# First MLP's down-product with the tokens of g standing in TensorE and y turned by VectorE

## The diff under test

In the down-product the tokens of g now stand (128 at a time, three groups) and all 512 output features of the chunk's weights move. y gathers in three banks (GROUPS = 3, QUADS = 4), tokens by features. All products with g's high part come first and wait for it alone; those with the low part follow behind a wait of their own. The fourth bank now alternates with h_ps for the up-product. At a tile's end VectorE transposes the three banks in blocks of 32x32 into SBUF, and 16 stores put the blocks in their places in DRAM, in runs of 32 floats. ScalarE no longer copies or stores y. The second MLP loads y in runs of 128 floats.

```diff
-        y_stage = at("y_stage", YS, [P, KT, TOK])
+        y_stage = at("y_stage", YS, [P, GROUPS, MODEL])
...
-        def up_bank(first_tile, j):
-            if first_tile:
-                return h_ps if j else acc[3]
-            return pt_ps if j % 2 else h_ps
+        def up_bank(j):
+            return acc[3] if j % 2 else h_ps
...
-            def store_y(t):
-                sp.wait_ge(y_act_done, t + 1)
-                sp.wait_ge(y_dve_done, t + 1)
-                sp.dma_start(y_dram[:, :, bass.ds(t * TOK, TOK)], y_stage[:, :, :]).then_inc(y_stored, 16)
+            def store_y(t, q):
+                rows = y_stage[CHUNK * q:CHUNK * (q + 1)].rearrange("p g (k m b) -> p m g k b", m=QUADS, b=CHUNK)
+                for m in range(QUADS):
+                    sp.dma_start(y_dram[CHUNK * m:CHUNK * (m + 1), bass.ds(t * GROUPS, GROUPS), :,
+                                        CHUNK * q:CHUNK * (q + 1)], rows[:, m]).then_inc(y_stored, 16)
             with sp.Fori(1, TILES - 2) as t:
-                store_y(t - 1)
+                sp.wait_ge(y_turned, t * GROUPS)
                 for c in range(HEADS):
+                    if c < QUADS:
+                        store_y(t - 1, c)
                     load_unit((t + 1) * HEADS + (c + 4), c % 2)
...
             def down(t, j, first_tile):
                 n = t * CH1 + j
-                pe.wait_ge(g_lo_done, n + 1)
+                pe.wait_ge(g_hi_done, n + 1)
                 if first_tile:
                     pe.wait_ge(w_lo_done, 2 * j + 2)
-                elif j == 0:
-                    pe.wait_ge(y_act_done, t)
-                    pe.wait_ge(y_dve_done, t)
                 w = slot(2 * j + 1)
-                for f in range(KT):
-                    c = slice(f * P, (f + 1) * P)
-                    last = three(acc[f][:, 0:TOK], w[:, 0, c], w[:, 1, c], g_hi[:, j % 2], g_lo[:, j % 2],
-                                 j == 0, j == CH1 - 1)
+                for i in range(GROUPS):
+                    if j == 0 and not first_tile:
+                        pe.wait_ge(y_turned, t * GROUPS - (GROUPS - 1 - i))
+                    m = slice(i * P, (i + 1) * P)
+                    nc.tensor.matmul(acc[i][:, :], g_hi[:, j % 2, m], w[:, 0], start=j == 0, stop=False)
+                    nc.tensor.matmul(acc[i][:, :], g_hi[:, j % 2, m], w[:, 1], start=False, stop=False)
+                pe.wait_ge(g_lo_done, n + 1)
+                for i in range(GROUPS):
+                    m = slice(i * P, (i + 1) * P)
+                    last = nc.tensor.matmul(acc[i][:, :], g_lo[:, j % 2, m], w[:, 0], start=False, stop=j == CH1 - 1)
                 last.then_inc(down_done, 1)
...
@@ scalar @@
-            def empty_y(t): ...            # two copies, y_stage[:, 0] and [:, 1]
@@ vector @@
             def empty_y(t):
                 dve.wait_ge(down_done, (t + 1) * CH1)
-                if not isinstance(t, int) or t >= 1:
-                    dve.wait_ge(y_stored, t * 16)
-                nc.vector.tensor_copy(y_stage[:, 2], acc[2][:, 0:TOK])
-                nc.vector.tensor_copy(y_stage[:, 3], acc[3][:, 0:TOK]).then_inc(y_dve_done, 1)
+                if t >= 1:
+                    dve.wait_ge(y_stored, t * Y_STORES)
+                for i in range(GROUPS):
+                    nc.vector.transpose(y_stage[:, i], acc[i][:, :]).then_inc(y_turned, 1)
```

More of the change, by code:

```diff
@@ L67 @@
 HALF = TOK // 2
+GROUPS = TOK // P
+QUADS = P // CHUNK
+Y_STORES = 16 * QUADS * QUADS
 V_SLOTS = 4
@@ L239, in attention_mlp_kernel @@
         down_done = sem("down_done")
-        y_act_done = sem("y_act_done")
-        y_dve_done = sem("y_dve_done")
+        y_turned = sem("y_turned")
         y_stored = sem("y_stored")
@@ L544, in _, with y_rows @@
                         load_w(n + W_STAGE + W_MORE)
-            def store_y(t):
-                sp.wait_ge(y_act_done, t + 1)
-                sp.wait_ge(y_dve_done, t + 1)
-                sp.dma_start(y_dram[:, :, bass.ds(t * TOK, TOK)], y_stage[:, :, :]).then_inc(y_stored, 16)
+            def store_y(t, q):
[3 more added lines that the diff above has]
+                                        CHUNK * q:CHUNK * (q + 1)], rows[:, m]).then_inc(y_stored, 16)
             with sp.Fori(1, TILES - 2) as t:
-                store_y(t - 1)
+                sp.wait_ge(y_turned, t * GROUPS)
                 for c in range(HEADS):
+                    if c < QUADS:
+                        store_y(t - 1, c)
                     load_unit((t + 1) * HEADS + (c + 4), c % 2)
-            store_y(TILES - 3)
+            sp.wait_ge(y_turned, (TILES - 2) * GROUPS)
             for c in range(HEADS - 4):
+                store_y(TILES - 3, c)
                 load_unit((TILES - 1) * HEADS + c + 4, c % 2)
             def y_part(s, q, h):
-                return y_dram.rearrange("p (h q) n -> p h q n", h=2)[:, h:h + 1, q, s * TOK2:(s + 1) * TOK2]
+                return y_dram[:, s * TOK2 // P:(s + 1) * TOK2 // P, 2 * h + q, :]
+            def y_rows(y_in):
+                return y_in.rearrange("p t (g n) -> p (t g) n", n=P)
             def load_y_first():
-                sp.wait_ge(y_stored, 16 * 3)
+                sp.wait_ge(y_stored, Y_STORES * 3)
                 sp.wait_ge(up_done, (TILES - 1) * CH1)
@@ L566, in load_y_first @@
                 for h in range(2):
-                    sp.dma_start(y_in0[:, 2 * h:2 * h + 2].rearrange("p (h t) c -> p h (t c)", h=1), y_part(0, 0, h))\
+                    sp.dma_start(y_rows(y_in0[:, 2 * h:2 * h + 2]), y_part(0, 0, h))\
                         .then_inc(y_first[0], 16)
                 for h, y_in1 in enumerate((y_in1a, y_in1b)):
-                    sp.dma_start(y_in1.rearrange("p (h t) c -> p h (t c)", h=1), y_part(0, 1, h))\
+                    sp.dma_start(y_rows(y_in1), y_part(0, 1, h))\
                         .then_inc(y_first[1], 16)
@@ L574, in load_y @@
                 if q == 0:
-                    sp.wait_ge(y_stored, 16 * TILES)
+                    sp.wait_ge(y_stored, Y_STORES * TILES)
                     sp.wait_ge(ws_lo_done, PRODUCTS * PAIRS2 * s)
@@ L579, in load_y @@
                 for h in range(2):
-                    sp.dma_start(wr[:, 2 * h:2 * h + 2].rearrange("p (h t) c -> p h (t c)", h=1), y_part(s, q, h))\
+                    sp.dma_start(y_rows(wr[:, 2 * h:2 * h + 2]), y_part(s, q, h))\
                         .then_inc(y_loaded, 16)
@@ L634, in _ @@
             load_y_first()
+            sp.wait_ge(y_turned, (TILES - 1) * GROUPS)
+            for q in range(QUADS):
+                store_y(TILES - 2, q)
             load_ab(0)
@@ L642, in _ @@
                         load_wo()
+                        sp.wait_ge(y_turned, TILES * GROUPS)
+                        for q in range(QUADS):
+                            store_y(TILES - 1, q)
                         load_wo_last()
@@ L931, in up @@
                 n = t * CH1 + j
-                h = up_bank(first_tile, j)
-                if not first_tile:
+                h = up_bank(j)
+                if not first_tile or j >= 2:
                     pe.wait_ge(g_done, n - 1)
-                elif j >= 2:
-                    pe.wait_ge(g_done, n)
                 if first_tile:
@@ L1031, in _ @@
             tile(0, 2)
-            pe.wait_ge(g_done, CH1)
             with pe.Fori(1, TILES - 2) as t:
@@ L1077, in product @@
                     else:
-                        pe.wait_ge(y_act_done, TILES)
+                        pe.wait_ge(y_turned, TILES * GROUPS)
                 elif k == K_M5:
@@ L1110, in bank_ready @@
                     else:
-                        pe.wait_ge(y_dve_done, TILES)
+                        pe.wait_ge(y_turned, TILES * GROUPS)
                 else:
@@ L1149, in _ @@
                                 if mat:
-                                    pe.wait_ge(g_done, TILES * CH1)
+                                    pe.wait_ge(g_done, TILES * CH1 - 1)
                                 open_bank(y_ps[mat], mat)
@@ L1240, in bend @@
                     act.wait_ge(g_done, n)
-                nc.scalar.activation(g_neg[:, :], up_bank(first_tile, j)[:, 0:TOK], ACT.Relu, scale=-1.0).then_inc(neg_part, 1)
+                nc.scalar.activation(g_neg[:, :], up_bank(j)[:, 0:TOK], ACT.Relu, scale=-1.0).then_inc(neg_part, 1)
             def hi_g(t, j, first_tile):
@@ L1249, in hi_g @@
                 nc.scalar.activation(g_hi[:, j % 2], g_raw[:, :], ACT.Copy).then_inc(g_hi_done, 1)
-            def empty_y(t):
-                act.wait_ge(down_done, (t + 1) * CH1)
-                if not isinstance(t, int) or t >= 1:
[L1255 to L1262, removed]
             def tile(t, attention):
@@ L1302, in tile @@
                         continue
-                    if c == 0 and not first:
-                        empty_y(t - 1)
                     if attention == 2 or c < HEADS - 1:
@@ L1453, in _ @@
                 hi_g(TILES - 1, j, False)
[L1454 to L1457, removed]
```

(8 more changed lines are left out.)

## What the kernel has to compute

```python
def reference(**kwargs):
    attn_out = _attn_ref(...)               # (4, 8, 768, 64)
    x = attn_out.transpose(0, 2, 1, 3).reshape(3072, 512)
    x = _moe_ref(x=x, ...)                  # first MLP
    return _moe2_ref(x=x, ...)              # second MLP

def _moe_ref(x, w_in, w_out, alpha):        # d_model 512, d_ff 2048
    h = x @ w_in
    g = np.maximum(h, 0.0) + alpha * np.minimum(h, 0.0)
    return (g @ w_out).astype(np.float32)   # "down": y

def _moe2_ref(x, w_a, w_b, w_out):          # d_ff 1536
    a = x @ w_a
    b = x @ w_b
    return (a * b @ w_out).astype(np.float32)
```

## The kernel as it stood

| what | value |
|---|---|
| median of 3 runs | 1134.12 us (1134.08 to 1136.12) |
| profiled execution | 1134.74 us, span 1132.9 us |
| PE busy | 1126.9 us (99%) x6006 |
| PEld busy | 1028.7 us (91%) |
| DVE busy | 868.5 us (77%) x2090 |
| ACT busy | 643.2 us (57%) |
| POOL busy | 427.5 us (38%) |
| DMA | 35800 packets, 130.72 MB; under 512 B 3472, under 2 KB 7952 |
| TensorE's granted clock | 1.0 in every stretch |

### One profiled run, no edit

The page is one execution under the profiler, slowest core; times in us unless marked ns, Lnnn a source line. Parts: engine busy times, 40 slices in busy tenths (PEclk is TensorE's granted clock), DMA queues, the critical chain, the costliest instruction groups (busy, mean ns, idle before and its releaser), DMA issues.

```text
span 1132.9 us, 18870 instructions
## 1 busy us (share of the span) xinstructions
PE 1126.9 (99%) x6006; PEld 1028.7 (91%) x6007; DVE 868.5 (77%) x2090; ACT 643.2 (57%) x1502; POOL 427.5 (38%) x405
## 2 busy tenths in 40 slices
PE   9999999999999999999999999999999999999998
PEld 7999999999999999999999888888888888888887
DVE  6888888888888888888444798997666897666675
ACT  7876656566666565655344555565445565444453
POOL 6997777777777776775244000000000000000000
PEclk9999999999999999999999999999999999999999
DMA  8353212112121121220212645578211178211054
GB/s 293 120 182 107 84 64 91 63 62 91 63 91 62 63 91 62 81 82 12 104 38 71 227 149 213 205 252 284 77 53 59 38 247 273 94 40 73 1 192 162
DMA packets 35800, 130.72 MB, mean 115 GB/s; under 512 B 3472, under 2 KB 7952, under 8 KB 33424
## 3 DMA queue, kind: packets, MB, share of 16 engines
q1 hardware_dynamic: 34528, 128.14, 33.2%
q10 hardware_dynamic: 1200, 1.70, 0.4%
HBM read 106.24 MB, written 23.59 MB: 115 GB/s over the span
## 4 chain that ended last, share of the span: by engine, by line
PE 94%; POOL 3%; DMA 1%; DVE 1%; issue 1%; ACT 1%; SPq 0%; DVEq 0%; POOLq 0%; ACTq 0%
PE bank L833 15%; PE bank L835 15%; PE bank L834 15%; PE bank L839 10%; PE bank L840 10%; PE bank L841 10%; PE pair_ps L839 5%; PE pair_ps L840 5%; PE pair_ps L841 5%; PE pair_ps L853 2%; PE pair_ps L924 2%; POOL w_first L730 1%; POOL kq L715 0%; DMA y_stage<-w 0%; DMA pairs_early<-pairs 0%
## 5 line engine op out<-in xcount | busy, mean ns | idle before, releaser
L774 POOL TENSOR_TENSOR g_lo<-g_raw,g_hi 128x384 fp32r<-128x384 f32 x96 | 97.5, 1016 | 78.8 <-ACT g_hi L1249 78.8
L840 PE MATMUL bank<-yc,ws 128*128 128x512 f32 x324 | 126.0, 389 | 0.0
L839 PE MATMUL bank<-yc,ws 128*128 128x512 f32 x324 | 126.0, 389 | 0.0
L841 PE MATMUL bank<-yc,ws 128*128 128x512 f32 x324 | 126.0, 389 | 0.0
L1249 ACT ACTIVATE g_hi<-g_raw 128x384 fp32r<-128x384 f32 x128 | 67.3, 526 | 92.2 <-DVE g_raw L1625 88.9
L1581 DVE STREAM_TRANSPOSE pt_turned<-prob 32x128 f32<-32x128 f32 x384 | 115.5, 301 | 4.6
L1211 ACT ACTIVATE prob<-prob,neg_max 96x128 f32<-96x128 f32 x220 | 85.7, 391 | 45.4 <-DVE neg_max L1555 45.2
L1625 DVE SCALAR_TENSOR_TENSOR g_raw<-g_neg,al,bank 128x384 f32<-128x384 f32 x128 | 78.7, 614 | 42.6 <-ACT g_neg L1241 39.6
L1241 ACT ACTIVATE g_neg<-bank 128x384 f32<-128x384 f32 x128 | 62.9, 491 | 81.0 <-PE bank L835 80.5
L1419 ACT ACTIVATE p_split<-p_all 128x512 fp32r<-128x512 f32 x126 | 77.2, 630 | 53.1 <-PE bank L841 39.3
L1601 DVE TENSOR_REDUCE x_raw<-pair_ps 64x384 f32<-64x768 f32 x56 | 53.2, 950 | 60.7 <-PE pair_ps L924 60.6
(11 more groups left out here) (197 smaller groups left out, 3227.6 us busy)
## 6 DMA issues: line engine op xcount, KB each, us to landing
wo_parts<-wo_dram SPq DMA_DIRECT2D x42, 768.0 KB, 4.8
u_raw<-units SPq DMA_DIRECT2D x53, 576.0 KB, 3.7
wr<-w_ab SPq DMA_DIRECT2D x18, 1024.0 KB, 5.1
wo_dram<-wo_stage SPq DMA_DIRECT2D x14, 768.0 KB, 8.7
y_dram<-y_stage SPq DMA_DIRECT2D x6, 768.0 KB, 4.2
out<-o_stage SPq DMA_DIRECT2D x9, 512.0 KB, 4.7
y_stage<-w SPq DMA_DIRECT2D x16, 256.0 KB, 2.9
wr<-y_dram SPq DMA_DIRECT2D x8, 512.0 KB, 5.6
```

Of the source, the lines that this page charges most:

```text
L774: nc.gpsimd.tensor_tensor(g_lo[:, j % 2], g_raw[:, :], g_hi[:, j % 2].bitcast(F32), ALU.subtract)\
L839: nc.tensor.matmul(out_ap, w_hi, m_hi, start=first, stop=False, skip_group_check=True)
L840: nc.tensor.matmul(out_ap, w_hi, m_lo, start=False, stop=False, skip_group_check=True)
L841: return nc.tensor.matmul(out_ap, w_lo, m_hi, start=False, stop=True, skip_group_check=True)
```

## A guess before measuring

The prediction took TensorE, by the distance between matmul starts, to bound the kernel where the change acts. Saving 0.04 us a chunk, 5.1 us over 128 chunks, about 4.7 after tile 0's shortfall, gave 1129.6 us, range 1126.5 to 1135.5.

## On the chip

The edit hardly moved the run time (+0.25%).

The changed kernel takes 1137.85 us, the median of 9 runs (1136.21 to 1138.98), beside 1135.03 us for the kernel before, run with it (9 runs, 1133.86 to 1136.12). The ratio is 1.0025, with a 95% interval of 1.0016 to 1.0033: about 2.8 us slower. The forecast was 1129.6 us and its range ended at 1135.5.

A forecast was written before the change was run, and what follows sets the result against it.

The forecast's parts named there:

- Where the change acts, TensorE sets the time: In the 188 to 258 us stretch TensorE is busy for all 70.00 us, VectorE for 57.52, ScalarE for 43.23.
- Two starts of 512 columns lie 0.227 us apart, so a down-product takes 9 x 0.2267 = 2.04 us instead of 2.08: Down-product: 9 matmuls of 512 columns replace 12 of 384; three fixed parts go, saving 0.04 us a chunk.
- the gain of 4.7: Whole kernel: 5.1 us saved over 128 chunks, about 4.7 us because tile 0 won't give all of it.
- A turn of 512 columns should take about 0.7 us: VectorE at a tile's end: three turns, 2.1 us, replace two copies of 0.55 us, 1.1 us, seven times.
- should wait little: Next tile's first down-product comes over 2.5 us after this one's last; VectorE has 12 us of idle in 70.
- The small stores hold up the next unit's load: Slower case: stores on the one queue stall ScalarE, then TensorE, 1 to 2 us a tile; about 1139 us; slower 0.16.
- The wait moved for the low part only loosens: Down-product: moving the wait for g's low part was said only to loosen; no size given.
- Tile 0 won't give all of it: Tile 0 is partly held by the splitting of weights, so about 4.7 us is gained instead of 5.1.

## Afterwards

### Why the prediction was wrong

**The main cause.** TensorE sets the time here, and the change makes it alternate between 384 moving columns (up) and 512 (down). In these runs each such switch slows the matmuls behind it. Steady, matmuls of 384 columns start 173.3 ns apart and those of 512 columns 226.7. Behind a widening (384 to 512) the starts lie 229 233 236 224 231 236 228 232 231 ns apart, 40 ns too much in nine; behind a narrowing (512 to 384) 171 175 178 185 176 182, 26 ns too much in six. That is 66 ns for a down-product and the up-product behind it, against the 40 ns that three matmuls fewer save. The measured loss is 33 ns for every two chunks where 80 ns of gain were forecast. With the up-products widened to 512 as well, everything else of the change kept, the nine starts of a down-product stood at 226 or 227 ns and it took 2.040 us. With only the down-product widened in the kernel before, where the weights still stand, the uneven starts appeared in full, 41 and 26 ns.

**"Where the change acts, TensorE sets the time": right.** It is busy for all 70.00 us of the 188 to 258 us stretch before and after.

**"Two starts of 512 columns lie 0.227 us apart, so a down-product takes 9 x 0.2267 = 2.04 us instead of 2.08": the step that failed.** The 0.227 us was read in the second MLP, where 512-column matmuls follow each other without end, and carried to a place where they come nine at a time between others of 384. There a down-product between two ups took 2.081 us, no less than the 2.080 before. The one behind the scores (256 columns), where a width changes in both kernels, did gain: 2.068 against 2.087. (The sum has a slip of its own: 1134.12 less the gain of 4.7 is 1129.4, not 1129.6.) The Trainium skill, TensorE: Matmul & The Clock Gate, section Back-to-back issue gap, gives a matmul's distance as N / 2.4 + 2.5 ns in isolation. The trace shows 13 ns over N / 2.4 when steady, and up to 23 ns behind a widening; the measurement decides. That formula has no term for what ran before, and the sum in the prediction had none either.

**The up-product was taken as untouched: the missing term.** Its code is the same, but it now comes behind a wider down and takes 2.106 us instead of 2.080. Two ups and two downs together lose 33 ns, and eight times that makes 0.27 us of a 74 us tile (74.08 before, 74.35 after). From the end of tile 1's first down to the end of tile 7's last, each taken at its last matmul's start, the change took 508.92 us where 506.63 were needed before: 2.29 us, about 1.9 of it by these steps.

**"A turn of 512 columns should take about 0.7 us": right.** It took 0.67 us in the median, 0.71 at the head of each three. **The down-product "should wait little" for VectorE's turns: right, but something else waited once.** No wait of a down-product for a turn is in the trace. From the first down of tile 1 to the first of tile 2 it was 74.74 us where the later tiles take 74.35, so 0.4 us more, once. The largest piece is one wait of the mixing matmuls, whose start came 0.48 us after the one before instead of 0.18 and which the trace puts down to GpSimd's low part of the probabilities. Whether VectorE's longer turns made that part late wasn't tried.

**"The small stores hold up the next unit's load" was the way named in which it could end slower: not what happened.** 128 stores of 48 KB landed after 3.2 us in the median, the DMA share rose from 0.18 to 0.26 in the stretch, the load of a unit landed after 3.8 us (3.7 before), and no wait of TensorE in the trace ends with a landing. The slower side came true for another reason.

**"The wait moved for the low part only loosens" (products with g's high part no longer wait for its low part): it does no harm, and is worth nothing.** With the products in the old order behind one wait the ratio to the kernel before was 1.0022 (1.0013 to 1.0031), beside 1.0025 (1.0016 to 1.0033) with the change whole.

**"Tile 0 won't give all of it": it gives nothing reliable.** From its first down to that of tile 1 (at their last matmuls) the kernel before took 79.83 us in its profiled run. With the change it was 79.28, with the products back in the old order behind one wait 78.93, and in the run with the last tile reordered, whose code is the same up to there, 81.29. In the last one ScalarE sat idle for 3.99 us at 81 us until a piece of the weights had landed, against 1.64 us in the changed kernel's profile, and TensorE waited 0.9 and 0.7 us behind it. So the length of tile 0 followed the landing of weights, and differed by 2 us between two runs of the same code. The profiled run of the changed kernel, at 1136.21 us, is the fastest of its nine, and its span is only 1.5 us above the other: 2.3 lost behind tile 0, 0.8 gained in tile 0 and ahead of it. From the last down-product on both take 514.8 us. Of the 2.8 us between the medians 2.3 are read from the traces behind tile 0. The remaining half microsecond probably lies in tile 0, but no pair of runs settles it.

What happens inside TensorE behind a change of width isn't shown. The distances repeat to a nanosecond or two in every kernel and with either operand standing, which speaks against contention with another engine; that wasn't tried by itself. Nor do the runs separate the number of columns from the part of the PSUM bank that is written, since both change together.

### What to carry to other kernels

On a path that TensorE sets, add up the distances between starts, and read the distance of a shape where it stands in the same company as it will in the new kernel. A shape's steady rate, taken from a long run of it, was only a floor here. When two products take turns, fewer and wider matmuls in one of them save a fixed part each (13 ns here), but each change of width cost 26 or 40 ns here, also in the neighbour whose code isn't touched. Giving both one width removed that, and putting two of one width in a row halved it, but neither made this kernel faster: the first moved more columns, and the second brought a new wait of 0.87 us for a bank. Before trusting a rate, look in the trace of the kernel before for a place where the two shapes already meet: here it lay at 613 and 616 us, with the same distances.

### What the runs showed of the hardware

- Behind a change of the moving width from 384 to 512 columns (float32r, 128x128 standing, clock 1.0) the starts of the next nine matmuls lie 229 233 236 224 231 236 228 232 231 ns apart, then 227. Behind 512 to 384 it is 171 175 178 185 176 182, then 173. It made no difference whether g or the weights stood, how the banks followed each other, or whether there was a wait in between.
- Where the scores (256 columns) or the mixing (192) stand between, there is a disturbance too: 233 236 228 232 231 in a down behind the scores, and 202 176 182 in an up behind the mixing, in the kernel before as well (177 174 175 for its down of 384 behind the scores).
- A VectorE transpose of 128x512 float32 from PSUM in blocks of 32x32 took 0.67 us in the median of 24 (0.67 to 0.72), one of 32x128 from SBUF 0.30.
